# Four PSUM buffers for h in the first six token tiles, with two row maxima taken ahead

### Which function is being tuned?

```
def _moe_ref(x, w_in, w_out, g_ln):          # x 1536x512, w_in 512x1024, w_out 1024x512
    h = x @ w_in
    e = exp(h - max(h))                      # row by row
    sm = e / (sum(e) + 1e-09)
    solu = h * sm
    mu, var = mean(solu), mean((solu - mu) ** 2)
    ln = (solu - mu) / sqrt(var + 1e-06) * g_ln
    return ln @ w_out
def _moe2_ref(x, w_in, w_out):               # w_in 512x2048, w_out 2048x512
    h = x @ w_in
    g = where(h > 0, h, exp(min(h, 0)) - 1)
    return g @ w_out
```

### What was edited?

`psH(m)` goes round all four PSUM tensors for tiles 0 to 5 (`m % 4`), so tile 2 is in `banks[2]`, tile 3 in `banks[3]`, tiles 4 and 5 in `banks[0]` and `banks[1]`. Tile 6 and later stay in `banks[1]`. On PE, tile 2 waits for the last normalised attention output, tile 3 for the last `xlo_ready`, tiles 4 and 5 for DVE's end with the halves of tiles 0 and 1. DVE takes the maxima of tiles 0 and 1 one after the other and then both products, and ACT the exponentials of both before their squares; the maxima of tile 4 stand in their ordinary place. In group 0, DVE normalises row 0 and POOL rows 1 and 2. ACT's exponential has one more wait, for the square of the tile before the last.

```diff
         def pool_rows(g):
-            return 1 if g == 0 else TG
+            return 2 if g == 0 else TG
 ...
         def psH(m):
 
-            return banks[m % 2 if m < 2 * TG else 1]
+            return banks[m % 4 if m < 2 * TG else 1]
 ...
                 if m >= 2:
                     act.wait_ge(solu_ready, 2 * (m - 1))
+                    act.wait_ge(sq_ready, m - 1)
 ...
-                h_exp(m)
+                if m != 1:
+                    h_exp(m)
+                if m == 0:
+                    h_exp(1)
 ...
-                if m != TG + 1:
+                if m != 1:
                     row_max(m)
+                if m == 0:
+                    row_max(1)
                 if m == TG:
                     variance(0)
 ...
                 row_solu(m)
                 if m == TG:
-
                     layernorm_factors(0)
-                    normalise_row(0)
-                    row_max(m + 1)
-                    normalise_row(1)
+                    for i in range(TG - pool_rows(0)):
+                        normalise_row(i)
 ...
-                if m >= 2:
-                    before = m - 2 if m < 2 * TG else m - 1
+                if m == 2 and x == 0:
+                    pe.wait_ge(xn_ready, UNITS // TG)
+                if m == 3 and x == 0:
+                    pe.wait_ge(xlo_ready, UNITS // TG)
+                if m >= 4:
+                    before = m - 4 if m < 2 * TG else m - 1
                     pe.wait_ge(solu_ready, 2 * before + x + 1)
```

### Where does the old version spend its time?

One profiled execution on the slowest core, in us unless ns is written; L12 is line 12 of the kernel. 1 busy time (PEld: TensorE's weight loads), 2 busy tenths in 40 slices (PEclk: granted clock), 3 DMA queues, 4 the chain that ended last, 5 costly groups with the idle time before them and its releaser, 6 DMA issues.

```text
span 515.1 us, 8571 instructions
## 1 busy us (share of the span) xinstructions
PE 489.7 (95%) x3312; PEld 411.0 (80%) x3312; DVE 232.1 (45%) x624; ACT 212.2 (41%) x433; POOL 132.4 (26%) x129
## 2 busy tenths in 40 slices
PE   3899898969999999999999999999999999999997
PEld 2677676758798898999988888888888888888885
DVE  3456666345833554453465545233233333332331
ACT  2477777325733363454644343132222223221222
POOL 2988969700120020023365434000000000000000
PEclk9999999989999999999999999999999999999999
DMA  9999994620000000080000000020000002000002
GB/s 183 188 219 241 225 221 126 232 96 0 0 2 1 0 1 1 18 310 1 0 1 0 1 1 1 0 83 0 1 0 1 0 0 81 0 0 0 0 0 81
DMA packets 45766, 29.83 MB, mean 58 GB/s; under 512 B 39596, under 2 KB 39596, under 8 KB 44716
## 3 DMA queue, kind: packets, MB, share of 16 engines
q1 hardware_dynamic: 45732, 29.37, 22.8%
HBM read 26.21 MB, written 3.15 MB: 57 GB/s over the span
## 4 chain that ended last, share of the span: by engine, by line
PE 89%; DVE 3%; ACT 2%; issue 2%; DMA 2%; SPq 1%; POOL 1%; DVEq 0%
PE bank L907 12%; PE bank L909 12%; PE bank L908 12%; PE bank L1115 8%; PE bank L1114 8%; PE bank L1113 8%; PE bank L1069 4%; PE bank L1071 4%; PE bank L1070 4%; PE bank L987 4%; PE bank L951 3%; PE bank L968 2%; DMA kraw<-in_k 2%; PE bank L1055 2%; PE bank L999 1%
## 5 line engine op out<-in xcount | busy, mean ns | idle before, releaser
L665 ACT ACTIVATE ex<-bank 128x512 f32<-128x512 f32 x48 | 28.7, 598 | 127.9 <-PE bank L909 127.9
L909 PE MATMUL bank<-yt_lo,w2in_hi 128*128 (+1 forms) x192 | 74.7, 389 | 0.0
L908 PE MATMUL bank<-yt_hi,w2in_lo 128*128 (+1 forms) x192 | 74.7, 389 | 0.0
L1113 PE MATMUL bank<-w2out_hi,g_hi 128*128 128x512 f32 x192 | 74.7, 389 | 0.0
L1114 PE MATMUL bank<-w2out_lo,g_hi 128*128 128x512 f32 x192 | 74.7, 389 | 0.0
L907 PE MATMUL bank<-yt_hi,w2in_hi 128*128 (+1 forms) x192 | 74.7, 389 | 0.0
L1115 PE MATMUL bank<-w2out_hi,g_lo 128*128 128x512 f32 x192 | 74.7, 389 | 0.0
L885 DVE TENSOR_SCALAR ex<-ex 128x512 f32<-128x512 f32 x48 | 21.6, 450 | 116.4 <-ACT ex L665 116.4
L890 DVE TENSOR_TENSOR g_lo<-gf,g_hi 128x512 fp32r<-128x512 f32 x48 | 46.5, 969 | 35.9 <-ACT g_hi L673 35.9
L673 ACT ACTIVATE g_hi<-gf 128x512 fp32r<-128x512 f32 x48 | 30.3, 632 | 49.0 <-DVE gf L887 49.0
L1069 PE MATMUL bank<-lnt_hi,wout_hi 128*128 128x384 f32 x128 | 45.6, 356 | 1.2 <-DVE lnt_lo L844 1.2
(11 more groups left out here) (103 smaller groups left out, 849.9 us busy)
## 6 DMA issues: line engine op xcount, KB each, us to landing
w2in_raw<-in_w_in SPq DMA_DIRECT2D x1, 4096.0 KB, 12.2
w2out_raw<-in_w_out SPq DMA_DIRECT2D x4, 1024.0 KB, 9.4
vblocks<-in_v SPq DMA_DIRECT2D x15, 256.0 KB, 5.6
kraw<-in_k SPq DMA_DIRECT2D x16, 192.0 KB, 6.5
qraw<-in_q SPq DMA_DIRECT2D x16, 192.0 KB, 5.3
out<-osb SPq DMA_DIRECT2D x12, 256.0 KB, 2.1
vw<-in_v SPq DMA_DIRECT2D x7, 384.0 KB, 7.4
win_raw<-in_w_in SPq DMA_DIRECT2D x4, 512.0 KB, 6.2
```

The costliest lines, as they stand in the source:

```text
L908: pe.matmul(acc, al, bh, start=False, stop=False)
L909: last = pe.matmul(acc, ah, bl, start=False, stop=(i == n - 1))
L1113: pe.matmul(dst, g_hi[:, j % GS, cols], w2out_hi[:, j, :], start=(j == 0), stop=False)
```

### How fast was the old version?

| | |
|---|---|
| median of 3 executions | 515.35 us (514.03 to 520.0) |
| the profiled execution: its time | 516.95 us |
| the profiled execution: its span in the trace | 515.1 us |
| PE busy | 489.7 us (95%) |
| DVE busy | 232.1 us (45%) |
| ACT busy | 212.2 us (41%) |
| POOL busy | 132.4 us (26%) |

### Faster or slower?

Faster: a run takes 1.3% less time than it did.

The changed kernel takes 508.94 us (median of 4 executions, 508.42 to 511.22), the kernel before 515.84 us (514.03 to 520.0); the ratio is 0.9868, with a 95% interval of 0.9824 to 0.9912. That is inside the predicted range of 508.8 to 513.6, but only just, 2.4 us under the predicted time, and faster by over 1%, to which the prediction gave 0.38. Executions more than 1.5% slower than the fastest of their kernel are left out of every median, range and ratio in this document.

A forecast was written before the change was run, and what follows sets the result against it. PE, holding 89% of the chain that ended last, was taken as the bound, with DVE and ACT setting the first y product. 516.95 - 5.31 = 511.6 us, set toward 510.0, gave 511.3; range 508.8 to 513.6, 8 in 10.

The forecast's parts named there:

- PE's gap and its clock: Between attention and first layer, PE stands 4.16 us for tile 0's buffer; new buffers save 4.1 of gap, 1.6 of clock.
- The price of the clock: Around tile 2, the clock falling to 1.2 GHz after the gap costs 7.03 - 5.44 = 1.59 us.
- The chain that sets the first y product: DVE and ACT steps, not PE's 5.7 us, set the first y product: 133.63 against 138.94, 5.31 us gained.
- The steps: DVE/ACT chain: 4.66 us from tile 3's `hm` to the first normalised row, 5.31 from tile 4's `hm` to first y product.
- The order of the changes: Pairing tiles 0 and 1: ACT's second exponential is in time, so DVE no longer waits 0.84 us for ACT there.
- The reason given for DVE's row: Group 0: DVE normalised row 1 while ACT made the exponential, so taking it away shortens nothing on the chain.
- The rival that POOL gets in DVE's way: Normalising rows: if POOL comes first, DVE stands for a row, 512.8 us, or 514.0 with both; chance 0.06.
- The sum against the median: Whole time: the profiled execution's 1.6 us above the 515.35 median taken as the 1.59 of fallen clock.
- the 511.6 that two readings seemed to meet in: Whole time: 516.95 - 5.31 with the clock's fall, or median 515.35 - 3.7 without it, both 511.6 us.
- The other end, 510.0: Whole time if the median run includes the clock's fall: 515.35 - 5.3 = 510.0 us.
- The slower rival: Behind the new gap before the first y product, the clock stays low over 10.6 us, time passes 517; chance 0.03.
- the prediction's first rival: The clock falls in the new gap before the first y product, price 1.59 us, giving 513.2 us; chance 0.1.

The follow-up runs named there:

- e11: The kernel before, unchanged, profiled once more: 515.42 us in one execution; 29.80 us from DVE's first maxima to the first y product (S).
- e3: Changed kernel with two buffers for h again, leaving the pairing of tiles 0 and 1 and POOL's two rows: median 515.31 us, ratio to before 0.9989.
- e5: Changed kernel with each tile's maxima and exponentials in its own turn, tiles 0 and 1 not paired: median 513.41 us, ratio to before 0.9953.
- e2: The four buffers and their waits alone, with DVE's and ACT's order and POOL's share as in the kernel before: median 513.94 us, ratio 0.9959.
- e6: Changed kernel with POOL's share back at one row, DVE normalising rows 0 and 1 in a line: median 512.40 us, ratio to before 0.9939.
- e1: The kernel before, unchanged, timed and profiled again: median 515.93 us, ratio 0.9989; 28.64 us from DVE's first maxima to the first y product.
- e12: The changed kernel, unedited, measured again: median 509.87 us, ratio to before 0.9894.
- e7: The kernel before with PE's gap ahead of tile 2 filled by 18 extra matmuls nobody reads: median 513.26 us, ratio 0.9946.

### Why was the prediction right, and where it was off?

**PE's gap and its clock.** Right. The wait of 4.16 us named the buffer of tile 0, and with more buffers it is gone. The price of the clock, 1.59 by rows, is 1.43 to 1.54 by the filled gap where the fall is as short as in the profile before; in e11 it was 2.70, which no row of the prediction could show.

**The chain that sets the first y product.** Right, and this was the step that mattered: PE alone had 5.7 us to give (from the first maxima to the turns it came to 26.48 - 20.60 = 5.88), the chain gave 5.48 where 5.31 was predicted. The steps came out as summed (4.65 from the `hm` of tile 3 to the first normalised row, 5.30 from the `hm` of tile 4 to the first y product). Nearly all of the 0.17 that was missed is in the products: from product to `nmu` they take 1.34 when the exponential is already there, not the 1.41 read from a product that ran behind ACT, once for tile 0 and once for tile 1.

**The order of the changes.** That the pairing removes DVE's waits for ACT was right (1.99 us), and that it pays only with the buffers stands in the chain of the prediction and is shown by e3.

**POOL.** The time of its two rows was right (2.94 predicted, 2.93 measured), and so was their price of nothing. The reason given for DVE's row was too weak. The prediction said that taking it off DVE shortens nothing on the chain; that is right against the interleaved order (e5 and e2 have one S). But once the maxima of tile 4 stand in their ordinary place, the row would have cost 1.53 us, not its 0.72 (e6), because it meets POOL's. The rival that POOL gets in DVE's way was about the right mechanism, in an order of work that the change avoids.

**The sum against the median: the step that was off.** The prediction took the 1.6 us between the profiled execution and the median for the fallen clock, and so put the median among executions whose clock doesn't fall, which gain only 3.7 us. None such was seen: in all profiles with two buffers and an open gap (before, e1, e3, e11) the clock fell in it, twice for longer than in the profile of before, and none of the 82 recorded executions of the kernel before has a mean clock above the 0.997 of one fall. What else scatters the time of one program by some us is the attention: its end lay between 107.62 and 110.41 us in three profiles of the kernel before and between 106.48 and 112.42 in all fourteen. So the gain in S was 5.5 us or more wherever it was measured, and the 511.6 that two readings seemed to meet in was one reading and a coincidence. By the filled gap, an execution without the fall would have gained 27.10 - 23.05 = 4.05 us, not 3.7. The other end, 510.0, would have been the forecast. That the measured 508.94 still lies in the range, by 0.14 us, is luck: the range reached so low for the scatter, and the first set of the changed kernel, like the second, had an early end of the attention in its profile (107.36 and 107.24). From this come the chances: with 5.5 to 6.75 us as the forecast, over 1% would have been the likely case.

**The slower rival.** The clock did not fall behind the new gap of the changed kernel in any of its three profiles (1.62 to 1.64 us of idle time behind 0.8 us of transposes). It did in e2 and e6, where the two waits around the transposes add up to 3.4 and 3.0 us; in e5, with 3.4 us, it didn't. The mechanism was real, its price 1.5 and 1.7 us (377.7 and 377.9 from the first y product to the end against 376.2), about the 1.59 of the prediction's first rival and not the 5 that the slower one would have needed.

### What carries over to other kernels?

When PE waits for a buffer at a seam between stages, PSUM that the stage before has just released can serve as a third buffer for a few tiles; three were enough here. But first work out which chain sets PE's next stop: PE's own gap, with its clock, is the upper bound of the gain, the chain through the other engines decides how much of it is kept, and the same reordering that is worth 2 us behind the buffers is worth nothing ahead of them. And before a difference between one profile and a median is given a cause, look at the scatter of the stages that the change doesn't touch.

### What did the runs show of the hardware?

- A gap of 4.2 us in a dense stream of matmuls cost between 1.4 and 2.7 us more than itself in clock, and matmuls that nobody reads, put into the gap, got it back. The Trainium skill ("TensorE: Matmul & The Clock Gate", "What's actually happening") names idling as what brings the lower clock. By that rule, the traces agree: the clock fell in or behind a stop of PE. It was low for 3.4 us in two profiles (before, e1) and for 6.8 to 6.9 us in two others (e11, e3), and it outlasted the stop by 3.1 to 5.8 us with PE at work.
- The clock also fell in the attention, behind stops much shorter than 4.2 us: behind one of 1.68 us in e12, behind stops of 1.01 and 0.53 us in e7, where it then stayed at 0.50 for some 10 us of small matmuls without a stop. It did not fall behind the 1.62 to 1.64 us ahead of the first y product in three profiles of the changed kernel. What brings it on in one execution and not in the next was not settled.
- The attention's end differs without a fall too: 110.41 in the profile of before and 107.36 in that of after, with a granted clock of 1.00 up to there in both. The cause is not shown.
- Two DVE instructions over 128x1024 fp32 in SBUF beside one of POOL: the first was not slowed (0.81), POOL's took 1.74 instead of 1.20, and what follows the second DVE one came some 0.8 us late (2.28 us after the first one's start, where two of them in a line are 2 x 0.72 = 1.44).
